# Second routed expert layer in units of 64 rows instead of 128

**Trace summary.** The page is one execution under the profiler, slowest core; times in us unless marked ns, Lnnn a source line. Parts: engine busy times, 40 slices in busy tenths (PEclk is TensorE's granted clock), DMA queues, the critical chain, the costliest instruction groups (busy, mean ns, idle before and its releaser), DMA issues.

```text
span 760.5 us, 13800 instructions
## 1 busy us (share of the span) xinstructions
PE 684.1 (90%) x4974; PEld 484.4 (64%) x4975; DVE 253.4 (33%) x755; ACT 261.9 (34%) x713; POOL 139.8 (18%) x139
## 2 busy tenths in 40 slices
PE   6999999999998939889871699999999999999993
PEld 3666666766766626655541576776776776776771
DVE  4667667666765651222125201000100100100100
ACT  4766666676673462322231011111111111111110
POOL 4121222222210011321220111111111111111111
PEclk9999999999998958999895599999999999999998
DMA  6456566566321613899467111100288601011000
GB/s 127 112 146 159 145 181 161 149 173 167 115 63 43 214 7 131 320 390 381 151 227 226 31 33 37 41 28 28 77 324 321 239 28 34 22 41 35 27 28 13
DMA packets 108921, 98.36 MB, mean 129 GB/s; under 512 B 76568, under 2 KB 81704, under 8 KB 108880
## 3 DMA queue, kind: packets, MB, share of 16 engines
q1 hardware_dynamic: 102240, 86.94, 36.2%
q0 software_dynamic: 5152, 10.58, 4.6%
q10 hardware_dynamic: 1488, 0.30, 0.2%
HBM read 89.82 MB, written 12.48 MB: 135 GB/s over the span
## 4 chain that ended last, share of the span: by engine, by line
PE 81%; DMA 9%; DVE 4%; issue 2%; ACT 2%; POOLq 0%; DVEq 0%; ACTq 0%; POOL 0%
PE out_ps L1414 19%; PE pS L1401 16%; PE out_ps L1249 7%; PE ring L1222 6%; PE pS L1188 6%; PE ring L1401 5%; PE out_ps L1445 4%; DMA probs<-x_mid,next_ids 4%; PE pS L1208 2%; PE ring L1260 2%; PE ring L1372 2%; DMA x_mid<-pT,this_ids 2%; PE pS L1425 2%; PE ring L1169 1%; DMA x_mid<-gate_pairs 1%
## 5 line engine op out<-in xcount | busy, mean ns | idle before, releaser
L1414 PE MATMUL out_ps<-w,probs 128*128 128x512 f32 x352 | 154.7, 592 | 0.0
L1401 PEld LDWEIGHTS pS<-probs,w 128*128 128x128 f32 x1056 | 123.7, 195 | 11.5 <-issue 10.0
L1401 PE MATMUL pS<-probs,w 128*128 128x128 f32 x1056 | 124.0, 278 | 1.0 <-ACT probs L766 1.0
L1414 PEld LDWEIGHTS out_ps<-w,probs 128*128 128x128 f32 x352 | 65.2, 190 | 73.7 <-issue 73.7
L802 ACT ACTIVATE probs<-pS 128x256 f32<-128x256 f32 x66 | 25.4, 385 | 236.0 <-PE pS L1401 236.0
L692 ACT COPY pT<-ring 128x384 f32<-128x384 f32 (+2 forms) x128 | 58.1, 494 | 71.3 <-PE ring L1222 70.5
L1144 DVE TENSOR_SCALAR pT<-out_ps,this_gate 128x512 f32<-128x512 f32 x22 | 16.5, 751 | 185.7 <-PE out_ps L1414 185.7
L611 POOL DMA_INDIRECT probs<-x_mid,next_ids x34 | 34.9, 1025 | 189.6 <-PE ring L1372 142.9
L716 ACT ACTIVATE probs<-pS,nmax 128x128 f32<-128x128 f32 (+3 forms) x128 | 66.3, 533 | 3.8 <-DVE nmax L918 2.7
L918 DVE TENSOR_REDUCE nmax<-pS 128x2 f32<-128x256 f32 (+1 forms) x64 | 51.3, 822 | 45.0 <-PE pS L1196 34.9
L1249 PE MATMUL out_ps<-pT,w 128*64 128x128 f32 (+3 forms) x896 | 60.6, 271 | 0.8 <-DVE w L909 0.8
(11 more groups left out here) (220 smaller groups left out, 756.0 us busy)
## 6 DMA issues: line engine op xcount, KB each, us to landing
w<-in_moe_w_dram SPq DMA_DIRECT2D x128, 512.0 KB, 7.5
x_mid<-x SPq DMA_DIRECT2D x8, 640.0 KB, 5.9
w<-in_q_dram SPq DMA_DIRECT2D x32, 128.0 KB, 2.4
w<-in_v_dram SPq DMA_DIRECT2D x32, 128.0 KB, 2.5
w<-in_k_dram SPq DMA_DIRECT2D x30, 128.0 KB, 2.5
probs<-x_mid,next_ids POOLq DMA_INDIRECT x34, 3.4
w<-in_q_dram SPq DMA_DIRECT2D x16, 32.0 KB, 2.6
w<-in_v_dram SPq DMA_DIRECT2D x16, 32.0 KB, 2.4
```

The source lines that it names most:

```text
L1401: last = nc.tensor.matmul(h_ps[f // 2][:, f % 2 * U:(f % 2 + 1) * U], w1_sb[n][:, c, f * P:(f + 1) * P], xT[:, c, :], start=c == 0, stop=c ...
L1414: last = nc.tensor.matmul(y_ps[:, :], hT[:, f, :], w2_sb[n][:, f, :], start=f == 0, stop=f == FC - 1)
```

**Timings so far.**

| what | value |
|---|---|
| median of 3 runs | 758.95 us |
| the profiled execution's own time | 762.22 us |
| its span in the trace | 760.5 us |
| TensorE busy over the span | 684.1 us (90%) |
| ScalarE / VectorE / GpSimd busy | 261.9 / 253.4 / 139.8 us |
| granted TensorE clock, mean | 0.944 |
| 440 to 480 us (second layer): TensorE busy, clock, DMA share | 40.0 of 40 us, 1.00, 0.12 |
| 560 to 600 us (second layer, weights being loaded): the same | 40.0 of 40 us, 1.00, 0.83 |
| TensorE's share of the chain that ended last | 81% |

**Computes.**

```python
def _moe2_ref(x, expert_emb, tau, w1, w2):
    N, D = x.shape                        # 2304, 512
    E = expert_emb.shape[0]               # 8;  w1 is (8, 512, 1024), w2 (8, 1024, 512)
    xn = x / (np.linalg.norm(x, axis=-1, keepdims=True) + 1e-06)
    en = expert_emb / (np.linalg.norm(expert_emb, axis=-1, keepdims=True) + 1e-06)
    logits = xn @ en.T / tau
    expert_idx = np.argmax(logits, axis=1)
    probs = softmax(logits)
    gate_w = probs[np.arange(N), expert_idx]
    out = np.zeros((N, D), dtype=np.float32)
    for e in range(E):
        mask = expert_idx == e
        h = np.maximum(x[mask] @ w1[e], 0.0)
        out[mask] = gate_w[mask, None] * (h @ w2[e])
    return out
```

**Change tried.** The second layer takes the first layer's unit of 64 rows and its function. The full-unit function goes away. In the second layer the first half of the hidden rows is turned inside the first product, after two of the four contraction steps of its second group, and not after the product as in the first layer; the turning of y and the second router's product stay with the first layer. ScalarE and VectorE fold the two halves of the result in the second layer too. The semaphores of these steps become pairs, one for each layer.

```diff
-    UNIT = [P // 2, P]
+    UNIT = [P // 2, P // 2]
...
-        blocks = [pr[:, at0 + C + MAXUS[0] + 1:at0 + C + 2 * MAXUS[0] + 1], blocks1[:, :]]
+        blocks = [blocks1[:, :]] * 2
...
+                with act.Fori(0, total) as u:
+                    for g in range(2):
+                        act.wait_ge(hidden[l], u * 2 + g + 1)
+                        nc.scalar.activation(h_row[:, g * (F // 4):(g + 1) * (F // 4)], h0_ps[g], ACT.Relu).then_inc(relued[l], 1)
+                    for g in range(2):
+                        act.wait_ge(h_turned[l], u * 2 + g + 1)
+                        nc.scalar.copy(hT0[:, 2 * g:2 * g + 2, :], hT0_ps[g].rearrange("p (c n) -> p c n", c=2)).then_inc(hT_kept[l], 1)
+                    act.wait_ge(x_turned[l], u + 2)
+                    keep_turned_x()
+                    if l == 0:
+                        keep_turned_y(u)
+
+                    act.wait_ge(y_done[l], u + 1)
+                    nc.scalar.copy(y_high, y_ps[UNIT[l]:P, :]).then_inc(y_moved[l], 1)
...
-                    with act.Fori(0, total) as u:
-                        for g in range(4):
-                            act.wait_ge(hidden[1], u * 4 + g + 1)
-                            nc.scalar.activation(hT[:, 2 * g:2 * g + 2, :],
-                                                 h_ps[g][:, 0:2 * U].rearrange("p (c n) -> p c n", c=2),
-                                                 ACT.Relu).then_inc(relued[1], 1)
-                        act.wait_ge(x_turned[1], u + 2)
-                        keep_turned_x()
...
                         dve.wait_ge(y_done[1], u + 1)
-                        nc.vector.tensor_scalar(yrow, y_ps[:, :], this_gate[:, :], None, ALU.mult).then_inc(y_kept[1], 1)
+                        dve.wait_ge(y_moved[1], u + 1)
+                        nc.vector.tensor_tensor(y_high, y_ps[half, :], y_high, ALU.add).then_inc(y_folded[1], 1)
+                        dve.wait_ge(y_folded[1], u + 1)
+                        nc.vector.tensor_scalar(yrow[half, :], y_high, this_gate[half, :], None, ALU.mult).then_inc(y_kept[1], 1)
...
-                def full_unit(u, n):
...
                 def small_unit(u, n):
 
-                    M, HF, HQ = UNIT[0], F // 2, F // 4
-                    pe.wait_ge(x_kept[0], u + 1)
+                    M, HF, HQ = UNIT[l], F // 2, F // 4
+
+                    def turn_hidden(g):
+
+                        pe.wait_ge(relued[l], u * 2 + g + 1)
+                        for i in range(2):
+                            last = nc.tensor.transpose(hT0_ps[g][:, i * P:(i + 1) * P],
+                                                       h_row[:, (2 * g + i) * P:(2 * g + i + 1) * P], ident[:, :])
+                        last.then_inc(h_turned[l], 1)
+
+                    pe.wait_ge(x_kept[l], u + 1)
                     for g in range(2):
                         for c in range(KC):
+                            if l and g and c == 2:
+                                turn_hidden(0)
                             for a in range(2):
                                 last = nc.tensor.matmul(h0_ps[g][a * M:(a + 1) * M, :], xT[:, c, 0:M],
                                                         w1_sb[n][:, c, a * HF + g * HQ:a * HF + (g + 1) * HQ],
                                                         start=c == 0, stop=c == KC - 1)
-                        last.then_inc(hidden[0], 1)
+                        last.then_inc(hidden[l], 1)
...
+                    pe.wait_ge(xrow_loaded[l], (u + 2) * 16)
                     turn_unit()
...
+                    if l == 0:
+                        turn_hidden(0)
+                    turn_hidden(1)
+                    if l == 0:
+                        turn_y(u)
+
+                    pe.wait_ge(y_kept[l], u + 1)
...
-                            if l == 0:
-                                small_unit(u, n)
-                            else:
-                                full_unit(u, n)
+                            small_unit(u, n)
```

More of the change, by code:

```diff
@@ L321, in attention_and_two_routed_ffns @@
         relued = [sem(f"relued{n}") for n in range(2)]
[L322 to L325, removed]
+        h_turned = [sem(f"h_turned{n}") for n in range(2)]
+        hT_kept = [sem(f"hT_kept{n}") for n in range(2)]
+        y_moved = [sem(f"y_moved{n}") for n in range(2)]
+        y_folded = [sem(f"y_folded{n}") for n in range(2)]
         tables_set = sem("tables_set")
@@ L781, in keep_turned_y @@
                                    yT_ps[:, :].rearrange("p (c n) -> p c n", c=KC)[:, :, 0:UNIT[0]]).then_inc(yT_kept, 1)
-                if l == 0:
-                    with act.Fori(0, total) as u:
[L785 to L791, removed]
-                        keep_turned_x()
-                        keep_turned_y(u)
-                        act.wait_ge(y_done[0], u + 1)
-                        nc.scalar.copy(y_high, y_ps[UNIT[0]:P, :]).then_inc(y_moved, 1)
-                    keep_turned_y(total)
-                else:
-                    with act.Fori(0, total) as u:
-                        for g in range(4):
-                            act.wait_ge(hidden[1], u * 4 + g + 1)
-                            nc.scalar.activation(hT[:, 2 * g:2 * g + 2, :],
-                                                 h_ps[g][:, 0:2 * U].rearrange("p (c n) -> p c n", c=2),
-                                                 ACT.Relu).then_inc(relued[1], 1)
-                        act.wait_ge(x_turned[1], u + 2)
-                        keep_turned_x()
@@ L1115, in _ @@
                         dve.wait_ge(y_done[0], u + 1)
-                        dve.wait_ge(y_moved, u + 1)
-                        nc.vector.tensor_tensor(y_high, y_ps[half, :], y_high, ALU.add).then_inc(y_folded, 1)
+                        dve.wait_ge(y_moved[0], u + 1)
+                        nc.vector.tensor_tensor(y_high, y_ps[half, :], y_high, ALU.add).then_inc(y_folded[0], 1)
                         dve.wait_ge(y_turned, u + 1)
                         dve.wait_ge(y_squared, u + 1)
-                        dve.wait_ge(y_folded, u + 1)
+                        dve.wait_ge(y_folded[0], u + 1)
                         nc.vector.scalar_tensor_tensor(yrow[half, :], y_high, xres[half, C:C + 1], xres[half, 0:C],
@@ L1394, in second_router @@
                     last.then_inc(z_done, 1)
-                def full_unit(u, n):
[L1398 to L1416, removed]
-                def small_unit(u, n):
-                    M, HF, HQ = UNIT[0], F // 2, F // 4
-                    pe.wait_ge(x_kept[0], u + 1)
+                def small_unit(u, n):
+                    M, HF, HQ = UNIT[l], F // 2, F // 4
[6 more added lines that the diff above has]
+                    pe.wait_ge(x_kept[l], u + 1)
                     for g in range(2):
                         for c in range(KC):
+                            if l and g and c == 2:
+                                turn_hidden(0)
                             for a in range(2):
@@ L1427, in small_unit @@
                                                         start=c == 0, stop=c == KC - 1)
-                        last.then_inc(hidden[0], 1)
-                    pe.wait_ge(xrow_loaded[0], (u + 2) * 16)
+                        last.then_inc(hidden[l], 1)
+                    pe.wait_ge(xrow_loaded[l], (u + 2) * 16)
                     turn_unit()
[L1432 to L1440, removed]
+                    if l == 0:
[4 more added lines that the diff above has]
+                    pe.wait_ge(y_kept[l], u + 1)
                     for f in range(FC // 2):
                         if f % 2 == 0:
-                            pe.wait_ge(hT_kept, u * 2 + f // 2 + 1)
+                            pe.wait_ge(hT_kept[l], u * 2 + f // 2 + 1)
                         for a in range(2):
@@ L1446, in small_unit @@
                                                     w2_sb[n][:, a * (FC // 2) + f, :], start=f == 0, stop=f == FC // 2 - 1)
-                    last.then_inc(y_done[0], 1)
-                    second_router(u)
+                    last.then_inc(y_done[l], 1)
+                    if l == 0:
+                        second_router(u)
                 with pe.Fori(0, E // NB) as half:
```

**Predicted.** TensorE was taken as the bound: the second layer goes from about 318 us to 40 x 8.2 = 328 us, 10 more; tables and fold add 2, late gathers 2; 759 + 14 = 773 us, range 761 to 785 in 8 of 10.

**After the run.** New time over old: 1.0302, so slower.

The kernel became slower: 781.54 us median of four runs (780.49 to 784.46) against 758.91 us, median of four (758.37 to 760.04). The ratio is 1.0302, with a 95% interval of 1.0272 to 1.0332; the move is +22.6 us.

The account below looks back on a forecast made before the run.

Parts of the forecast that it names:

- the direction: Whole kernel: slower, given a chance of 0.80, against 0.14 for faster and 0.06 for the same.
- this mechanism: Second-layer units: fixed work added per 64-row unit (turning input and hidden rows, waiting) outweighs removed padding, layer 10 us more.
- the products cost the same per row: Second-layer products: no cheaper per row; 16 records take 3.65 us for 64 rows against 7.03 us for 128.
- padding falls to about 40 units: Second-layer units: 22 units hold 2816 places for 2304 rows; units of 64 most likely number 40.
- the turn inside the first product costs 0.15 us net: Second-layer first product: the hidden-row turn put inside it adds perhaps 0.15 us net per unit.
- a unit put at 8.2 us: Second-layer unit of 64 rows: about 8.2 us on TensorE, so 40 units take 328 us.
- the other terms: Unit of 64 rows: y product about 3.49 us, first product 3.6 us, then about 0.97 us until the second product.
- 0.97 us pass between the first product and the second: Unit of 64 rows: second product waits about 0.97 us after the first, for second-group ReLU and ScalarE's copy.
- gathers landing late during the weight loads cost 2 us: Second layer during weight loads: late gathers, with far less slack per unit, add about 2 us.
- the wider sorting tables and the longer fold at the end add 2 us: Sorting tables and the fold at the kernel's end: wider and longer, together about 2 us more.
- it comes to 773 us: Whole kernel: 759 + 14 = 773 us, 761 to 785 in 8 cases of 10.
- the change gains if 38 units of 7.95 us come out (747 us): Second layer: six experts end in half-filled blocks, 38 units at 7.95 us give 302 us; faster given 0.14.

Follow-up runs that it names:

- the four experiments: Second layer of the changed kernel altered: both hidden turns behind product, 783.0 us; no hidden turn, 752.75; inserted turn in halves, 781.07; two input transposes moved inside, 802.77.

**Why the prediction came out as it did.**

The main cause of the loss is work that is paid once per unit, on an engine that never waits. TensorE's unit of 64 rows takes 8.48 us, and 40 of them take 339.2 us, where 22 units of 128 rows at 14.45 us took 317.9 us: 21.3 of the 22.6 us. The products of the fewer places are 26.8 us cheaper (40 x 7.04 against 22 x 14.02 us), but the rest of the units, which is the turning with what it costs around it, grew by 48.1 us (40 x 1.44 against 22 x 0.43 us). The largest piece of it is the turning of the hidden rows, 0.86 us per unit or 34 us in all, which the units of 128 rows with w1 stationary (loaded into TensorE ahead of the product) do not need. With this turn left out the unit took 7.62 us and the kernel 752.75 us, 0.8% less than the 757.89 us of the kernel before, run beside it. The prediction had the direction and this mechanism right; its time of 773 us was 8.5 us too low.

- *That the products cost the same per row.* Right. Without the hidden turn the two products take 3.49 + 3.55 = 7.04 us for 64 rows; the two products of a unit of 128 rows took 6.87 + 7.15 = 14.02 us.
- *That padding falls to about 40 units.* Right: exactly 40. Places fell from 2816 to 2560, by 9%, while the time of a place rose from 14.45 / 128 = 0.113 us to 8.48 / 64 = 0.133 us, by 17%.
- *That the turn inside the first product costs 0.15 us net.* This is the term that was mis-sized, within a unit put at 8.2 us. The first product took 3.58 us when both turns were put behind it and 4.08 us with the turn inside: 0.50 us, of which two transposes stream in 0.22 us and the rest is the change between 64-column pairs and full-width transposes and back. With the other terms, which came out within 0.05 us each, it makes 8.48 us in place of 8.2, or 11 us over 40 units. Moving two input transposes into the product as well, with no record added, cost a further 0.52 us per unit (802.77 us), by an estimate 0.3 us for the change of form and 0.2 us for a wait for the ReLU. Done in the neighbours' own 64-column form, the inserted turn left the product around it at 3.56 us, though it streamed longer itself (0.43 in place of 0.36 us); the kernel's time (781.07 us) did not show the 0.08 us per unit.
- *That 0.97 us pass between the first product and the second, for the ReLU and then the copy of the rows turned first.* Right for the changed kernel (0.92 us): the ReLU ended at 667.01, the copy at 667.27, and the second product began at 667.43. TensorE turned the other hidden rows meanwhile, and the trace does not tell which of the two it needed last. With both hidden halves turned behind the product, TensorE waited 0.34 us for the copy and the stretch took 1.43 us. So the inserted turn buys back what it costs: with it moved out the kernel took 783.0 us.
- *That gathers landing late during the weight loads cost 2 us.* Wrong at this unit length: TensorE was busy for 40.00 of 40 us with the DMA engines busy for 86% of the time. At 7.62 us per unit, without the hidden turn, they came late twice and cost 3.0 us.
- *That the wider sorting tables and the longer fold at the end add 2 us.* Too little: the end alone, from the last product on, took 15.5 us in place of 11.7. The fold explains 1.1 us of it; what the other 2.7 us behind the last scatter are stays open. The tables cost nothing that can be told: from TensorE's first sorting product to the layer's first product it was 17.2 us before, 17.6 us after, and 16.6 to 17.0 us in the four experiments.
- *That it comes to 773 us.* The errors cancel in part, which is luck: the turn's missing 11 us and the end's missing 1.8 us lie on one side, the 2 us for gathers and the scatter ahead of the layer on the other.
- *That the change gains if 38 units of 7.95 us come out (747 us).* It did not come: neither the count nor the length of a unit fell that far.

**What to carry to other kernels.**

When an engine runs without gaps, a smaller unit pays only if padding falls by more than the time of a place rises; count the units from the data and multiply by the unit's length. Work done once per unit, such as a turn of operands, is the first thing to look for, and choosing which operand is stationary can remove it altogether, as the units of 128 rows show; no run here tried that choice with 64 rows. Moving a transpose into a stream of paired half-width matmuls to hide a wait has a price of its own (0.50 us here, against the 0.51 us that it saved behind the product), so set that price against the wait before moving it.

**What the runs showed of the hardware.**

Changing the form of the stationary matrix has a price at full clock. A pair of full-width transposes, put between 64-column matmuls that run as pairs in both column halves, streams in about 0.22 us (starts 0.22 us apart when they follow other transposes) but lengthened the product by 0.50 us here, and one interruption more cost about 0.3 us, by an estimate, without any added record. The Trainium skill, in "TensorEngine Tiling (Array Packing)", section "Key Properties", says that "Changing tiling mode (not just tile) drains the TensorE"; the trace agrees in its times, with these numbers beside it, and with the turn done in the 64-column form, which left 2.59 + 0.97 us for the product around it in place of 2.70 + 1.02. A drain itself the trace does not show.

In these float32 products, 64 rows in paired column halves cost about the same per row as 128 rows in full width: after 16 records of 512 columns the next product starts 3.48 us later, against 6.87 us for twice the rows in the kernel before (640.82 to 647.69).
